# Operands of seven block products made by VectorE, one operation per tile, and output weights staged where y1 lay

## The diff under test

VectorE makes the eight mixes and fourteen low parts of the first pair of blocks, one operation behind each tile from tile 52 on; ScalarE's high parts start at tile 57. The split of the first unit's weights moves from tile 70 to tile 42. Layer 2's output weights are staged in eight places in y1 (blocks 2 and 3), loaded once those blocks' operands are made; the last two of 16 are split during the tiles NH+5 and NH+7. Six tiles of h in place of three are loaded ahead of layer 1's output product. At the end of the last unit VectorE's operations stand in another order.

```diff
-            g_hi_raw = place("g_hi_raw", [P, G_RING, NB])
...
             def c_in(n):
-                return (g_hi_raw, g_lo_raw)[n % 2][:, n // 2 % 2, :]
+                at = KC * NB * 2 + NB * (n % 8)
+                return y1[:, at:at + NB]
             def load_c(sp, n):
                 if n == 0:
-                    sp.wait_ge(s_out, NH)
-                after(sp, s_clo, n - 3)
+                    sp.wait_ge(s_mixlo, 2 * MIXED)
+                after(sp, s_clo, n - 7)
...
             def load_h(sp, n):
...
-                    if n == H_RING - 2:
-                        sp.wait_ge(s_h, NH)
...
             def round_g(act, n):
...
-                if n in (NH + 1, NH + 2):
-                    act.wait_ge(s_clo, FT - 2 if n == NH + 1 else FT)
...
-            SHORT_FROM, MIX_FROM, UNIT_FROM = 36, 53, 70
+            SHORT_FROM, UNIT_FROM, MIX_FROM = 36, 42, 52
             def c_chunks(u):
                 at = 2 * (u - HALF_F)
-                return range(at, at + 2) if 0 <= at < FT else ()
+                return range(at, at + 2) if 0 <= at < FT - 2 else ()
...
             def feed_sync(sp):
...
-                    if FROM - 2 <= n < FROM - 2 + EARLY:
-                        load_h(sp, n - FROM + 2)
-                for n in range(EARLY, NH):
+                    if FROM - 8 <= n < FROM - 8 + H_RING:
+                        load_h(sp, n - FROM + 8)
+                for n in range(H_RING, NH):
                     load_h(sp, n)
...
+                    if u == UNITS - 1:
+                        load_c(sp, FT - 2)
+                        load_c(sp, FT - 1)
...
             def feed_scalar(act):
...
-                    if MIX_FROM <= n < MIX_FROM + MIXED:
-                        mix_hi(act, 0, n - MIX_FROM)
+                    if MIX_FROM + 5 <= n < MIX_FROM + 5 + MIXED:
+                        mix_hi(act, 0, n - MIX_FROM - 5)
...
                 for n in range(NH + 2, 2 * NH):
                     k, f = divmod(n - NH, FT)
                     round_g(act, n)
+                    if n in (NH + 5, NH + 7):
+                        split_c_hi(act, FT - 2 + (n - NH - 5) // 2)
...
             def feed_gpsimd(pool):
                 for f in range(FT):
                     split_b(pool, f)
                 short_lo(pool)
-                for n in range(8):
-                    mix(pool, 0, n)
-                for m in range(MIXED):
-                    mix_lo(pool, 0, m)
                 sums(pool, 0)
...
+                split_c_lo(pool, FT - 2)
+                split_c_lo(pool, FT - 1)
             def feed_vector(dve):
...
                     rest_of_g(dve, n)
                     if n in (UNIT_FROM + 3, UNIT_FROM + 4):
                         w2_lo(dve, 0, n - UNIT_FROM - 3)
+                    if MIX_FROM <= n < MIX_FROM + 8:
+                        mix(dve, 0, n - MIX_FROM)
+                    if MIX_FROM + 8 <= n < MIX_FROM + 8 + MIXED:
+                        mix_lo(dve, 0, n - MIX_FROM - 8)
...
                         make_c12(dve, u - 1)
+                    if u == UNITS - 1:
+                        rest_of_g(dve, NH)
                     make_u4(dve, u)
...
                     make_c11(dve, u)
                     if u == UNITS - 1:
-                        rest_of_g(dve, NH)
                         rest_of_g(dve, NH + 1)
                     make_u3(dve, u)
                     make_c22(dve, u)
+                slope(dve, NH + 2)
                 make_c21(dve, UNITS - 1)
+                rest_of_g(dve, NH + 2)
                 make_c12(dve, UNITS - 1)
-                slope(dve, NH + 2)
-                for n in range(NH + 2, 2 * NH):
+                slope(dve, NH + 3)
+                for n in range(NH + 3, 2 * NH):
```

More of the change, by code:

```diff
@@ L932, in fused_kernel @@
             s_blo = sem("s_blo")
-            s_cstage = [sem(f"s_cstage{i}") for i in range(4)]
+            s_cstage = [sem(f"s_cstage{i}") for i in range(8)]
             s_chi = sem("s_chi")
@@ L1002, in c_in @@
             def c_in(n):
-                return (g_hi_raw, g_lo_raw)[n % 2][:, n // 2 % 2, :]
+                at = KC * NB * 2 + NB * (n % 8)
+                return y1[:, at:at + NB]
             def load_c(sp, n):
                 if n == 0:
-                    sp.wait_ge(s_out, NH)
-                after(sp, s_clo, n - 3)
-                sp.dma_start(c_in(n), w2_out[:, n, :]).then_inc(s_cstage[n % 4], 16)
+                    sp.wait_ge(s_mixlo, 2 * MIXED)
+                after(sp, s_clo, n - 7)
+                sp.dma_start(c_in(n), w2_out[:, n, :]).then_inc(s_cstage[n % 8], 16)
             def split_c_hi(act, n):
-                act.wait_ge(s_cstage[n % 4], 16 * (n // 4 + 1))
+                act.wait_ge(s_cstage[n % 8], 16 * (n // 8 + 1))
                 act.wait_ge(s_prod[3], HALF_F)
@@ L1168, in mix_raw, with mix @@
                 return wb_lo_raw if s else wa_lo_raw
-            def mix(pool, s, n):
+            def mix(eng, s, n):
                 c, step = divmod(n, 4)
@@ L1175, in mix @@
                 if n == 0:
-                    pool.wait_ge(s_y1, 5 if s else 3)
+                    eng.wait_ge(s_y1, 5 if s else 3)
                     if s:
-                        pool.wait_ge(s_out, NH)
+                        eng.wait_ge(s_out, NH)
                     else:
-                        pool.wait_ge(s_h, NH)
+                        eng.wait_ge(s_h, NH)
                 if step == 0:
-                    pool.tensor_tensor(t1, b12, b11, ALU.subtract).then_inc(s_mix, 1)
+                    eng.tensor_tensor(t1, b12, b11, ALU.subtract).then_inc(s_mix, 1)
                 elif step == 1:
-                    pool.wait_ge(s_mix, 8 * s + n)
-                    pool.tensor_tensor(t2, b22, t1, ALU.subtract).then_inc(s_mix, 1)
+                    eng.wait_ge(s_mix, 8 * s + n)
+                    eng.tensor_tensor(t2, b22, t1, ALU.subtract).then_inc(s_mix, 1)
                 elif step == 2:
-                    pool.tensor_tensor(t3, b22, b12, ALU.subtract).then_inc(s_mix, 1)
+                    eng.tensor_tensor(t3, b22, b12, ALU.subtract).then_inc(s_mix, 1)
                 else:
-                    pool.wait_ge(s_mix, 8 * s + n - 1)
-                    pool.tensor_tensor(t4, b21, t2, ALU.subtract).then_inc(s_mix, 1)
+                    eng.wait_ge(s_mix, 8 * s + n - 1)
+                    eng.tensor_tensor(t4, b21, t2, ALU.subtract).then_inc(s_mix, 1)
             def mix_source(s, m):
@@ L1211, in mix_hi, with mix_lo @@
                 act.activation(mixed(s)[0][:, m, :], mix_source(s, m), ACT.Copy).then_inc(s_mixhi, 1)
-            def mix_lo(pool, s, m):
-                pool.wait_ge(s_mixhi, MIXED * s + m + 1)
-                pool.tensor_tensor(mixed(s)[1][:, m, :], mix_source(s, m), mixed(s)[0][:, m, :].bitcast(F32),
+            def mix_lo(eng, s, m):
+                eng.wait_ge(s_mixhi, MIXED * s + m + 1)
+                eng.tensor_tensor(mixed(s)[1][:, m, :], mix_source(s, m), mixed(s)[0][:, m, :].bitcast(F32),
                                    ALU.subtract).then_inc(s_mixlo, 1)
```

## The program it belongs to

```python
def reference(...):                       # everything float32
    attn = _attn_ref(q, k, v, M_prev, z_prev, beta)   # B, H, S, D = 4, 8, 576, 64
    x = attn.transpose(0, 2, 1, 3).reshape(2304, 512)
    h = x @ moe_w_in                      # 2304 x 2048
    g = where(h >= 1, h, where(h <= -1, 0, (h + 1) ** 2 / 4))
    x = g @ moe_w_out                     # y1: 2304 x 512
    h = x @ moe2_w_in                     # 2304 x 2048
    g = maximum(h, 0) + alpha * minimum(h, 0)
    return g @ moe2_w_out                 # 2304 x 512
```

## The kernel as it stood

| | |
|---|---|
| median of 3 runs | 1008.65 us (1007.9 to 1008.81) |
| profiled execution | 1008.84 us |
| its span | 1007.0 us |
| PE busy | 975.0 us (97%) |
| DVE busy | 605.6 us (60%) |
| ACT busy | 465.9 us (46%) |
| POOL busy | 348.2 us (35%) |
| granted clock of TensorE | 1.0 |

### One profiled run, no edit

How to read it: one execution, slowest core, us unless ns; L and a number is a source line. 1 busy time by engine, 2 the same in 40 slices (tenths; PEclk the granted TensorE clock), 3 DMA queues, 4 the chain that set the end, 5 groups by cost and what they waited for, 6 DMA issues and landing times.

```text
span 1007.0 us, 14976 instructions
## 1 busy us (share of the span) xinstructions
PE 975.0 (97%) x5328; PEld 782.7 (78%) x5328; DVE 605.6 (60%) x1163; ACT 465.9 (46%) x970; POOL 348.2 (35%) x314
## 2 busy tenths in 40 slices
PE   5889999999999999999999999999999999999998
PEld 3557777777777788978987778888888778888886
DVE  5886555555555400165768985455577776666655
ACT  5886666566566522355644663433233222232223
POOL 5886554334333047000005431866465400000000
PEclk9999999999999999999999999999999999999999
DMA  4344343333321156442532332344457553434423
GB/s 158 117 155 131 124 138 111 115 112 99 99 87 60 52 161 198 134 126 60 151 105 74 89 90 73 113 152 152 165 194 239 190 158 94 141 100 136 136 63 105
DMA packets 74185, 124.73 MB, mean 124 GB/s; under 512 B 8320, under 2 KB 20608, under 8 KB 74112
## 3 DMA queue, kind: packets, MB, share of 16 engines
q1 hardware_dynamic: 74112, 123.78, 39.0%
HBM read 81.28 MB, written 42.47 MB: 123 GB/s over the span
## 4 chain that ended last, share of the span: by engine, by line
PE 85%; POOL 5%; DVE 4%; issue 3%; ACT 2%; DMA 1%; SPq 0%; ACTq 0%; POOLq 0%
PE psum L189 20%; PE psum L1452 19%; PE psum L1464 15%; PE psum L1449 14%; PE psum L789 3%; PE psum L801 3%; DVE part L1051 2%; PE psum L1521 2%; PE psum L850 2%; PE psum L843 2%; PE psum L833 1%; PE psum L779 1%; PE psum L793 1%; ACT part L1057 1%; POOL wa_lo L439 1%
## 5 line engine op out<-in xcount | busy, mean ns | idle before, releaser
L1087 ACT ACTIVATE g_hi<-h_first 128x512 fp32r<-128x512 f32 (+1 forms) x108 | 63.6, 589 | 138.8 <-PE psum L1452 89.1
L189 PE MATMUL psum<-x_lo,wa_hi 128*128 128x512 f32 (+1 forms) x320 | 124.9, 390 | 0.0
L1449 PE MATMUL psum<-g_hi,wb_hi 128*128 128x512 f32 (+1 forms) x320 | 119.3, 373 | 4.4 <-DVE g_lo L1092 2.1
L189 PE MATMUL psum<-x_hi,wa_hi 128*128 128x512 f32 (+1 forms) x320 | 122.0, 381 | 0.8 <-ACT stage L161 0.6
L189 PE MATMUL psum<-x_hi,wa_lo 128*128 128x512 f32 (+1 forms) x320 | 122.2, 382 | 0.0
L1449 PE MATMUL psum<-g_hi,wb_lo 128*128 128x512 f32 (+1 forms) x320 | 118.0, 369 | 0.0
L1449 PE MATMUL psum<-g_lo,wb_hi 128*128 128x512 f32 (+1 forms) x320 | 117.8, 368 | 0.0
L1092 DVE TENSOR_TENSOR g_lo<-h_first,g_hi 128x512 fp32r<-128x512 f32 (+1 forms) x108 | 73.7, 683 | 68.9 <-ACT g_hi L1087 68.7
L1452 PE MATMUL psum<-wa_hi,g_hi 128*128 128x512 f32 x288 | 112.2, 390 | 1.7 <-ACT g_hi L1087 1.0
L1452 PE MATMUL psum<-wa_hi,g_lo 128*128 128x512 f32 x288 | 112.1, 389 | 0.0
L1452 PE MATMUL psum<-wa_lo,g_hi 128*128 128x512 f32 x288 | 112.0, 389 | 0.0
(11 more groups left out here) (177 smaller groups left out, 2112.4 us busy)
## 6 DMA issues: line engine op xcount, KB each, us to landing
spill<-stage SPq DMA_DIRECT2D x128, 256.0 KB, 2.0
h_first<-spill SPq DMA_DIRECT2D x88, 256.0 KB, 2.6
h_more<-spill SPq DMA_DIRECT2D x40, 256.0 KB, 2.6
q_raw<-in_qT SPq DMA_DIRECT2D x16, 320.0 KB, 3.4
q_nat<-in_q_nat SPq DMA_DIRECT2D x16, 320.0 KB, 3.3
v_nat<-in_v_nat SPq DMA_DIRECT2D x16, 320.0 KB, 3.2
k_raw<-in_kT SPq DMA_DIRECT2D x16, 288.0 KB, 3.1
w_in_stage<-in_w_in SPq DMA_DIRECT2D x16, 256.0 KB, 2.8
```

The source lines that it names most:

```text
L189: mm = pe.matmul(hid1(n), w[:, f, c * P:c * P + P], x[:, c, at:at + t], start=step == 0, stop=step == STEPS - 1)
L1087: act.activation(g_hi[:, n % G_RING, 0:t], h_in(n, t), ACT.Copy).then_inc(s_ghi, 1)
L1449: mm = pe.matmul(psum[:, 4 * (k % 2) + m, 0:t], w[:, f, cols], g, start=f == 0 and i == 0, stop=f == FT - 1 and i == 2)
```

## Measured

Faster: a run takes 1.1% less time than it did.

The kernel after takes 997.24 us (median of 4 runs, 997.03 to 999.57) beside 1008.73 us before in the same comparison: ratio 0.9893, 95% interval 0.9875 to 0.9910, so 11.5 us faster. The profiled execution took 997.03 us.

A forecast was written before the change was run, and what follows sets the result against it. The prediction took TensorE to set the time where the change acts, except in the operand stretch and the passage to layer 2's output: 1008.65 - 6.3 - 1.5 = 1000.9 us, 8 times in 10 within 998.8 to 1004.5.

The forecast's parts named there:

- this mechanism: Operand stretch, 540 to 600 us: GpSimd's work lengthens VectorE's clip and TensorE falls behind; 6.3 us taken as the loss.
- The count: Operand stretch: TensorE did 235 matmuls in 60 us where 270 would fit; the 35 missing worth 7.8 us at most.
- One operation per tile: 22 operations on VectorE, one in a tile: 0.69 us each against 1.08 us of waiting, about 0.4 us to spare.
- the two moves together: Operand stretch: 22 operations moved to VectorE and the first unit's weights split earlier; nearly all of 6.3 us comes back.
- the weights' time: First unit's weights split earlier, at tile 45, no longer piling up at layer 1's end; no size of its own.
- the deeper loads ahead of layer 1: Ahead of layer 1: off the path, since TensorE isn't idle there; no gain counted.
- The passage to layer 2's output product: Passage to layer 2's output: staging in y1 and VectorE's new order remove two waits, 1.7 us, of which 1.5 taken.
- TensorE's first wait there: Passage to layer 2's output: g's rounding waits for output weights staged in its buffers, 0.75 us; staging in y1 removes it.
- The second wait: Passage to layer 2's output: VectorE's slope work stands behind the last sums, 0.96 us; VectorE's new order removes it.

## Looking back

### Why the time fell further than predicted

**Main cause: GpSimd had slowed VectorE in the stretch where the operands are made, and 7.1 of the 11.8 us of the span come from there.** Before, VectorE's clip took 1.53 us beside GpSimd and 0.42 us without it, and a tile took it 2.93 us where TensorE's pace is 2.72; during the eight mixes its subtractions took 1.77 us for 0.69, so that TensorE stood idle for 3.5 us and ran behind late deliveries for the rest: from 560 to 590 us it shows no idle time and yet only 123 matmuls, where the kernel after does 134. (The 7.1 us are the time saved between two fixed events of the work, the copies of layer 1's output y1 for the third and the last block of tokens, 93.0 us apart before and 85.8 after.) The strongest evidence is a kernel in which nobody made those operands but GpSimd did 22 equally large subtractions, none of which anything had to wait for, with ScalarE's work and the split of weights at the times of before: it took 1004.45 us, where the kernel after takes 997.24, and the two copies were 93.0 us apart again. A run with ScalarE's old order and an idle GpSimd was not made; the traces show VectorE waiting 0.19 us a tile for ScalarE with and without GpSimd's work beside it, so the longer tile is the longer clip. One of TensorE's waits (1.34 us) has ScalarE in its chain, by the 1.86 us copy of y1 that the kernel after makes too, where VectorE is far enough ahead that TensorE doesn't wait for it. The Trainium skill (SBUF — State Buffer, Who interferes with whom) says that GpSimd and VectorE share a pair of SBUF ports that one instruction holds to its end while the other is blocked, and that a VectorE instruction takes part when it has two SBUF inputs or runs in a two-port mode. By that rule the trace agrees: behind a GpSimd subtraction of 1.29 us the clip grew by 1.11 us (1.53 - 0.42), and a g_lo that met none kept its 0.68 us.

**The prediction named this mechanism and took 6.3 us for it; it measured 7.1.** It had bounds of 3.5 us (TensorE's idle time) and 7.8 us (35 matmuls fewer than 60 us could hold) and chose between them. The count was the nearer bound, and it was high only because it took a tile as 2.67 us: at the 2.72 us of the kernel after, 30 were missing, worth 6.8 us.

**One operation per tile was to fit in VectorE's waiting time, and did.** After, a tile on VectorE is clip 0.42, larger 0.69, g_lo 0.69 and the operand 0.69 us, with 0.48 us of waiting left where about 0.4 was forecast (each record overlaps the next by some 0.08 us, so that the tile takes 2.72 us). The moved operation costs VectorE less (0.69) than its presence on GpSimd had cost it in the clip (1.11).

**The move between engines is not the whole of the stretch.** With the operands alone put back on GpSimd the kernel took 1001.0 us, and the stretch lost only 2.9 of its 7.1 us. With the first unit's weights moved back to the end as well it lost 1.0 more by the trace (1001.5 us). The remaining 3.3 us are left, by subtraction, for the later start of ScalarE's high parts, at tile 57 for 53. The traces show how: GpSimd's low parts follow the high parts, so four tiles came to lie between GpSimd's eight mixes and its fourteen low parts, and in those VectorE ran at 1.81 us a tile and won back its lead. It could then lose 0.21 us in each of the next fourteen (2.93 - 2.72, together 2.9 us) with little loss to TensorE, which did 131 matmuls from 560 to 590 us with the operands back on GpSimd and 123 in the kernel before. The prediction gave the 6.3 us to the two moves together and said nothing of this one; the weights' time, which it named, is worth nothing in the kernel after: with the weights alone back at tile 70 it took 997.35 us.

**The step that failed: the prediction put the deeper loads ahead of layer 1 at nothing, "off the path, since TensorE isn't idle there"; they measured 2.1 us.** TensorE was busy for 38.35 of 40 us between 400 and 440 us, and VectorE waited 12.82 us for the fourth tile of h, whose load stood behind eleven spills in SyncE's order. Six early loads in place of three, alone, took 1006.43 us for 1008.57 (ratio 0.9971 to 0.9992), and the first y1 copy came 2.4 us earlier. Kernels with the same three early loads differ by 1.8 us in that time (468.6 to 470.4 us), and those with six differ too (467.3 to 467.9 us at a granted clock of 1.0, up to 470.0 us at 0.997), so the size is rough; that there is a gain rests on the interval of the ten runs. This term, taken as nought, is larger than the distance from the range's low end, 998.8 us, to the measured 997.24.

**The passage to layer 2's output product: right place, one of two causes wrong, 2.2 us for a forecast of 1.5.** The staging in y1 and VectorE's new order alone took 1006.78 us for 1008.57 (ratio 0.9968 to 0.9990) and shortened the time from the last y1 copy to the first store by 2.2 us in its trace. The prediction laid TensorE's first wait there (0.75 us) on the rounding of g, which was to wait for the output weights staged in its buffers. But ScalarE had rounded that tile 3.7 us before TensorE went on; what came last was VectorE's g_lo, which stood behind three sums and took 1.17 us beside GpSimd's split of those weights, for 0.69 without it. The second wait (0.96 us) ended as the prediction had it, once VectorE had passed its last sums and made the slope of the next tiles. The two idle spans that the prediction read, 0.75 and 0.96 us, were all of TensorE's idle time there, and discounting them to 1.5 went the wrong way; TensorE did 80 matmuls from 800 to 820 us and does 90 now, which at 0.22 us each is 2.2 us. Which of the two edits gives how much was not tried.

**Sum.** 7.15 + 2.42 + 2.24 = 11.8 us of the span, 11.5 us of the medians. Against the forecast that is 0.8 us more from the operands, 0.7 us more from the passage and 2.4 us from the loads. The three parts alone gave 6.5, 2.1 and 1.8 us in their medians, 10.4 together, each with an interval of 1 to 2 us either way.

### What to carry to other kernels

A helper engine off the critical path can still set the pace by lengthening the steps of one that is on it: look for one operation of the same shape with two durations (here 0.42 and 1.53 us) and ask which engine was busy beside the longer. If the work can't move, spread it out, since some tiles without it let the feeding engine win back its lead: the same 22 unneeded subtractions cost 7.2 us with the old order and 2.9 us with four tiles between them and an earlier split of the weights. Price lost time by the count of matmuls against a full stretch and not only by idle time, and check for each load "ahead" what stands before it in its queue's order.

The Trainium skill (Perfetto Trace Analysis, Optimizing Scalar/DVE Operations) warns that moving operations between VectorE and GpSimd might not help, as they share a read port. Here the move to VectorE did help, by 2.9 us in the stretch: the same 128x512 subtraction takes 0.69 us on VectorE, which had 1.08 us of waiting in a tile to put it in, while on GpSimd it took 1.29 us or more and lengthened VectorE's clip by 1.11 us.

### What was not expected of the hardware

- GpSimd's operation need not be useful or waited for to cost VectorE time: 22 unneeded ones brought back the full 7.1 us at the old times (with the old order of high parts and weights) and 2.9 us with four free tiles among them.
- Both engines lose. Eight subtractions in a row on GpSimd, beside a busy VectorE, took 12.64 us (1.58 each), while a single one in a tile took 1.29 us; VectorE's subtractions went from 0.69 to 1.77 us at the same time.
- TensorE lost more than its idle time shows: 3.5 us idle, but 7.1 us of delay between two fixed events. In 30 us without recorded idle time it did 123 matmuls for 134.
- A wait can be put down to the wrong engine: the profile names ScalarE's g_hi for a wait of 1.23 us that ended 0.15 us after VectorE's g_lo.
